# Softmax sums split after their transpose, and attention inputs moved out of the operand ring

### What does this kernel compute?

```python
# attention: B, H, S, D = 4, 8, 576, 64
scores = scale * q @ k.T
scores = where((rel >= 0) & (rel < 128), scores + slope[h] * -abs(rel), -1e9)
attn = exp(scores - max(scores))
attn = attn / (sum(attn, -1) + 1e-9)
x = (attn @ v).transpose(0, 2, 1, 3).reshape(2304, 512)
# routed layer: 8 experts, 512 -> 1024 -> 512
P = exp(x @ w_gate - max);  8 times: rows and columns of P normalised
x = sum over e of P[:, e:e+1] * (relu(x @ w1[e]) @ w2[e])
# gated layer: 512 -> 2048 -> 512
h = x @ w_in;  out = (h * cos(h)) @ w_out
```

### What does the change do?

The row sums get a second column that holds 1e-9, and one reduction adds the two. The reciprocals are transposed as they are (10 rows instead of 20) and the split in high and low parts is made afterwards, by VectorE from the transpose in PSUM, into partitions 0 to 9 and 32 to 41 of `den_turned`; the spreading matrix has 42 rows accordingly. `turn_den` goes ahead of the last `mix` of its block instead of behind it. `spread` and `den_turned` move behind `probs`; queries, keys and bias move from `ring` to rows of `y`. With this the slots of the first period are loaded in the loop over the last attention blocks, and P4 right behind it, ahead of the next weights.

```diff
-        sums = place("sums", [PART, 2, 2, QT_N], F32)[0]
-        rden = place("rden", [PART, 2, QT_N], F32)[0]
-        rden_parts = place("rden_parts", [PART, 2, 2, 2, QT_N], F32R)[0]
+        sums = place("sums", [PART, 2, 2, QT_N, 2], F32)[0]
+        den = place("den", [PART, 2, QT_N], F32)[0]
+        rden = place("rden", [PART, 2, 2, QT_N], F32)[0]
...
-        share = region(ring_at + P3 * slot_size, ring_at + P7 * slot_size)
-        q_raw = share("q_raw", [PART, 2, S], F32)
-        k_raw = share("k_raw", [PART, 2, S], F32)
-        share = region(ring_at + P7 * slot_size, ring_at + ring_size)
-        bias = share("bias", [PART, H, 2 * PART], F32)
         last_at = y_at + 4 * (ROWS - PAIR_ROWS) * DM
         share = region(y_at, last_at)
         vv = share("vv", [PART, 2, QT_N, 2, D], F32)
-        spread = share("spread", [4 * QT_N, QT_N, 2, D], F32R)
-        den_turned = share("den_turned", [4 * QT_N, PART], F32R)
+        q_raw = share("q_raw", [PART, 2, S], F32)
+        k_raw = share("k_raw", [PART, 2, S], F32)
+        bias = share("bias", [PART, H, 2 * PART], F32)
...
         probs = share("probs", [PART, 4, 2, 2 * PART], F32)
+        spread = share("spread", [LANES + 2 * QT_N, QT_N, 2, D], F32R)
+        den_turned = share("den_turned", [LANES + 2 * QT_N, PART], F32R)
...
+        FIRST = {12: (P1, P2), 13: (P5,), 14: (P6,), 15: (P3, P7)}
...
                 load_v(m)
                 if m == 5:
                     load_w2(0)
+                for i in FIRST.get(m, ()):
+                    if i == P1:
+                        sp.wait_ge(bias_ok, 1)
+                    load_slot(0, 0, i, built=0)
                 for n, q in PIECES.get(m, ()):
                     store_operand(n, q)
+            load_slot(0, 0, P4, built=0)
             load_w1(1)
-
-            sp.wait_ge(bias_ok, 1)
-            sp.wait_ge(scored, 3 * BLOCKS)
-            for i in (P1, P2, P6, P3, P5):
-                load_slot(0, 0, i, built=0)
-            for q in range(3, 5):
-                store_operand(1, q)
-            sp.wait_ge(biased, ALL)
-            load_slot(0, 0, P7, built=0)
-            load_slot(0, 0, P4, built=0)
-            for q in range(5, PRODUCTS):
+            for q in range(3, PRODUCTS):
                 store_operand(1, q)
...
-                nc.tensor.transpose(den_bank[0:4 * QT_N, 0:PART],
-                                    rden_parts[:, m % 2, :, :, :].rearrange("p s h t -> p (s h t)").bitcast(F32),
+                nc.tensor.transpose(den_bank[0:2 * QT_N, 0:PART], rden[:, m % 2, :, :].rearrange("p h t -> p (h t)"),
                                     ident[:, :]).then_inc(den_mm, 1)
...
                 if g == 0 and m:
+                    turn_den(m - 1)
                     mix(3 * m - 1)
-                    turn_den(m - 1)
...
-            nc.vector.memset(sums[:, :, :, :], 1.0).then_inc(sums_clear, 1)
+            nc.vector.memset(sums[:, :, :, :, 0:1], 1.0).then_inc(sums_clear, 1)
+            nc.vector.memset(sums[:, :, :, :, 1:2], 1.0e-9).then_inc(sums_clear, 1)
+            nc.vector.memset(den_turned[:, :].bitcast(F32), 0.0).then_inc(den_clear, 1)
+            dve.wait_ge(den_clear, 1)
...
             def divide(m):
                 dve.wait_ge(exped, (m + 1) * NG)
-                nc.vector.tensor_scalar(sums[:, m % 2, :, :], sums[:, m % 2, :, :], 1.0e-9, None, ALU.add).then_inc(den_ok, 1)
-                dve.wait_ge(den_ok, m + 1)
                 if m:
                     dve.wait_ge(rden_ok, m)
-                nc.vector.reciprocal(rden[:, :, :], sums[:, m % 2, :, :]).then_inc(rden_raw, 1)
-                dve.wait_ge(rden_raw, m + 1)
+                nc.vector.tensor_reduce(den[:, :, :], sums[:, m % 2, :, :, :], AX.X, ALU.add).then_inc(den_ok, 1)
+                dve.wait_ge(den_ok, m + 1)
                 if m >= 2:
                     dve.wait_ge(den_mm, m - 1)
-                nc.vector.tensor_copy(rden_parts[:, m % 2, 0, :, :], rden[:, :, :]).then_inc(rden_hi, 1)
-                dve.wait_ge(rden_hi, m + 1)
-                nc.vector.tensor_tensor(rden_parts[:, m % 2, 1, :, :], rden[:, :, :],
-                                        rden_parts[:, m % 2, 0, :, :].bitcast(F32), ALU.subtract).then_inc(rden_ok, 1)
+                nc.vector.reciprocal(rden[:, m % 2, :, :], den[:, :, :]).then_inc(rden_ok, 1)

             def den_copy(m):
                 dve.wait_ge(den_mm, m + 1)
                 if m:
                     dve.wait_ge(den_spread, m)
-                nc.vector.tensor_copy(den_turned[:, :], den_bank[0:4 * QT_N, 0:PART]).then_inc(den_in, 1)
+                nc.vector.tensor_copy(den_turned[0:2 * QT_N, :], den_bank[0:2 * QT_N, 0:PART]).then_inc(den_hi, 1)
+                dve.wait_ge(den_hi, m + 1)
+                nc.vector.tensor_tensor(den_turned[LANES:LANES + 2 * QT_N, :], den_bank[0:2 * QT_N, 0:PART],
+                                        den_turned[0:2 * QT_N, :].bitcast(F32), ALU.subtract).then_inc(den_in, 1)
```

More of the change, by code:

```diff
@@ L195, in build @@
         turned, turn_act, turn_dve = sem("turned"), sem("turn_act"), sem("turn_dve")
-        mixed, den_ok, rden_raw, rden_hi, rden_ok = sem("mixed"), sem("den_ok"), sem("rden_raw"), sem("rden_hi"), sem("rden_ok")
-        spread_ok, den_mm, den_in = sem("spread_ok"), sem("den_mm"), sem("den_in")
+        mixed, den_ok, rden_ok = sem("mixed"), sem("den_ok"), sem("rden_ok")
+        spread_ok, den_mm, den_hi, den_in, den_clear = sem("spread_ok"), sem("den_mm"), sem("den_hi"), sem("den_in"), sem("den_clear")
         den_spread, den_out, x_out = sem("den_spread"), sem("den_out"), sem("x_out")
@@ L485, in _ @@
             pool.wait_ge(consts, CONSTS)
[L486 to L489, removed]
+            rows = LANES + 2 * QT_N
+            parts = [ident[0:rows, at:at + 2 * QT_N].rearrange("r (h t) -> r t h", h=2).unsqueeze(3)
+                     .to_broadcast([rows, QT_N, 2, D]) for at in (0, LANES)]
+            nc.gpsimd.tensor_tensor(spread[:, :, :, :], parts[0], parts[1], ALU.add).then_inc(spread_ok, 1)
             nc.gpsimd.memset(wg_pad[:, :, :], 0.0).then_inc(const_step, 1)
@@ L740, in _ @@
             product(0, 0, 1)
+            turn_den(BLOCKS - 1)
             mix(ALL // 2 - 1)
-            turn_den(BLOCKS - 1)
             product(0, 0, 2)
@@ L800, in expo @@
                                                 bias=neg_max[0:nq, n % 4, j:j + 1], scale=-1.0,
-                                                accum_out=sums[0:nq, m % 2, h, t:t + 1])
+                                                accum_out=sums[0:nq, m % 2, h, t, 0:1])
                 last.then_inc(exped, 1)
@@ L820, in _ @@
             act.wait_ge(consts, CONSTS)
-            act.wait_ge(sums_clear, 1)
+            act.wait_ge(sums_clear, 2)
             nc.scalar.activation(sk_max[:, 3:4], ident[:, 0:1], ACT.Exp)
```

### What did one profiled run look like?

The page is one execution under the profiler, slowest core; times in us unless marked ns, Lnnn a source line. Parts: engine busy times, 40 slices in busy tenths (PEclk is TensorE's granted clock), DMA queues, the critical chain, the costliest instruction groups (busy, mean ns, idle before and its releaser), DMA issues.

```text
span 2038.3 us, 32727 instructions
## 1 busy us (share of the span) xinstructions
PE 2017.0 (99%) x10806; PEld 1799.3 (88%) x10806; DVE 1006.2 (49%) x2102; ACT 690.9 (34%) x1657; POOL 679.3 (33%) x643
## 2 busy tenths in 40 slices
PE   8999999999999999999999999999999999999999
PEld 6778888998998998998998989989989898998998
DVE  7874454553433434433433434434344357766766
ACT  6762121221221221222212212212212354655655
POOL 4454523141423222241414222231414597423210
PEclk9999999999999999999999999999999999999999
DMA  4576753554635545535546446445446578644644
GB/s 141 169 257 273 284 220 147 237 191 175 257 150 215 226 172 204 232 150 219 215 154 253 180 185 237 190 175 237 172 194 245 199 301 312 258 169 197 234 156 156
DMA packets 99146, 424.97 MB, mean 208 GB/s; under 512 B 28432, under 2 KB 28432, under 8 KB 93968
## 3 DMA queue, kind: packets, MB, share of 16 engines
q1 hardware_dynamic: 99088, 424.20, 54.3%
HBM read 386.42 MB, written 37.75 MB: 208 GB/s over the span
## 4 chain that ended last, share of the span: by engine, by line
PE 96%; DVE 3%; issue 1%; ACT 0%; POOL 0%; DVEq 0%; ACTq 0%; POOLq 0%
PE bank L652 33%; PE bank L669 31%; PE mix_bank L669 16%; PE mix_bank L652 9%; PE bank L577 2%; PE mix_bank L594 2%; PE bank L556 2%; PE bank L614 1%; DVE h_lo L1212 0%; PE bank L686 0%; DVE probs L972 0%; DVE rden_parts L997 0%; DVE h_turn L1198 0%; DVE bias L1042 0%; PE bank L725 0%
## 5 line engine op out<-in xcount | busy, mean ns | idle before, releaser
L652 PE MATMUL bank<-ring,w 128*128 128x384 f32 x3960 | 723.0, 335 | 4.8 <-issue 2.8
L652 PEld LDWEIGHTS bank<-ring,w 128*128 128x128 f32 x3960 | 690.7, 188 | 12.9 <-issue 4.6
L669 PE MATMUL bank<-w,h_hi 128*128 128x512 f32 x1920 | 592.7, 390 | 0.1
L830 ACT ACTIVATE h_turn<-bank 128x384 f32<-128x384 f32 x360 | 176.4, 490 | 1019.2 <-PE bank L652 1017.8
L669 PEld LDWEIGHTS bank<-w,h_hi 128*128 128x128 f32 x1920 | 359.2, 188 | 72.9 <-DVE h_lo L1212 0.5
L669 PE MATMUL bank<-w,h_lo 128*128 128x512 f32 x960 | 374.8, 390 | 0.0
L669 PE MATMUL mix_bank<-w,h_hi 128*128 128x512 f32 x960 | 297.1, 391 | 2.0 <-DVE h_lo L1212 2.0
L433 POOL CAST w<-raw 128x512 fp32r<-128x512 f32 x80 | 51.9, 649 | 619.6 <-PE bank L652 619.6
L1118 DVE SCALAR_TENSOR_TENSOR h_lo<-bank,h_hi 128x384 fp32r<-128x384 f32 x288 | 159.7, 555 | 155.9 <-ACT h_hi L835 151.4
L1141 DVE SCALAR_TENSOR_TENSOR y<-bank,route,y 128x512 f32 x168 | 120.4, 751 | 197.2 <-PE bank L669 195.7
L652 PE MATMUL mix_bank<-ring,w 128*128 128x384 f32 x1080 | 216.6, 334 | 0.0
(11 more groups left out here) (117 smaller groups left out, 1779.8 us busy)
## 6 DMA issues: line engine op xcount, KB each, us to landing
ring<-operands SPq DMA_DIRECT2D x420, 768.0 KB, 8.0
operands<-staged SPq DMA_DIRECT2D x42, 768.0 KB, 4.6
raw<-in_wA SPq DMA_DIRECT2D x20, 1024.0 KB, 10.4
raw<-in_wB SPq DMA_DIRECT2D x20, 1024.0 KB, 6.2
k_raw<-in_kT SPq DMA_DIRECT2D x16, 288.0 KB, 2.9
q_raw<-in_qT SPq DMA_DIRECT2D x16, 288.0 KB, 3.4
out<-y SPq DMA_DIRECT2D x18, 256.0 KB, 2.4
vv<-in_v SPq DMA_DIRECT2D x32, 128.0 KB, 2.8
```

The source lines that it names most:

```text
L652: last = nc.tensor.matmul(bank[4 * f + PRODUCT_BANK[i]][:, 0:TOK], w1[:, i, w, c, fs], ring[:, i, x, c, :], start=(c == 0 and s == 0 and i ...
L669: last = nc.tensor.matmul(bank[Y_BANK[SUB * j + n]][:, :], h[:, j, f, ns], w2[:, w, f, :], start=(f == order[0] and s == 0), stop=(f == or ...
L830: nc.scalar.activation(h_turn[:, j, f, :], bank[src][:, 0:TOK], ACT.Copy, scale=scale).then_inc(kept, 1)
```

### What were the times without the change?

| what | value |
|---|---|
| time, median of 3 runs | 2037.98 us (2035.59 to 2039.67) |
| profiled execution, its own time | 2040.11 us |
| its span | 2038.3 us |
| mean granted TensorE clock | 0.995 |
| TensorE matmuls busy | 2017.0 us (99%) |
| VectorE busy | 1006.2 us (49%) |
| ScalarE busy | 690.9 us (34%) |
| GpSimd busy | 679.3 us (33%) |
| DMA | 424.97 MB, mean 208 GB/s |

### What was expected?

TensorE was taken to bound attention and the hand-over, except in blocks where GpSimd works; 8.0 us from four long blocks, 1.2 us from a wait and about one from the first and last blocks, together 10 us, gave 2028 us (2021 to 2035).

### Faster or slower?

About level: a run takes 0.34% less time than it did.

The changed kernel takes 2030.12 us (median, 2028.54 to 2032.13) against 2037.98 us, a ratio of 0.9966 with a 95% interval of 0.9953 to 0.998. The profiled execution has a span of 2030.2 us at a mean granted clock of 0.997; TensorE is busy for 2008.9 us instead of 2017.0, VectorE for 996.9 instead of 1006.2, with the same 10806 matmuls.

What follows compares the result with a forecast made beforehand.

Steps and rivals of the forecast that it cites:

- What slowed the kernel before: Attention blocks with GpSimd working: the reciprocals' cast takes up to 1.6 us instead of 0.17; TensorE idles 1-2 us, its clock falls.
- The new steps stay hidden: Between turning and spreading: a cast and a subtraction reading PSUM, about 0.3 us each, plus a 20-to-10 reduction, should stay hidden.
- The stalls' worth: Attention: the four blocks over 7.9 us lose 8.0 us together; the first and last blocks give about one more.
- The early slot loads: Hand-over to the first product period: slots load before attention ends, so the 1.2 us wait ahead of its fifth product goes.
- The other side that was named: Attention: slot loads (5.4 MB) delay its loads, four 1 us waits, 5 us lost elsewhere, near 2043 us; chance of slower 0.04.
- The sum: Whole kernel: together 10 us gained, the other 1890 us unchanged, giving 2028 us; chance of faster 0.87.

### Why was the prediction right in direction and size, and where it missed?

**What slowed the kernel before: right, but named too narrowly.** The prediction blamed the small SBUF-to-SBUF cast of the reciprocals on VectorE, stretched from 0.17 to 1.6 us while GpSimd works, for waits of TensorE and the clock that fell behind them. The stretch ends with the GpSimd instruction that runs at the time: the cast of 1.61 us ended at 94.91 us, GpSimd's subtraction at 94.89. In three of the four long blocks this cast was most of the delay (1.5 to 1.6 us); in the fourth the 1e-9 addition was held for 1.19 us and the cast for 0.48, by two GpSimd instructions one after the other.

What decides is the length of the whole series, from the addition to the subtraction with the reciprocal between them. In the kernel before it took 0.83 us in blocks of 7.86 us and 2.2 to 2.5 us in the four long ones. One unread copy added to the changed kernel, held for up to 1.0 us, made reduction, copy and reciprocal 1.3 us long and the block 8.07 us instead of 7.83 (2030.97 us in all); an unread addition of two SBUF operands in its place made the three up to 1.6 us long and the block up to 8.29 us (2031.35 us in all). So about 1.1 us of such delay are hidden (an estimate from these lengths), and what goes beyond reaches TensorE: in the block of 9.01 us it waited 0.62 us for VectorE's copy of the last turned probabilities and 0.45 us soon after.

**The main cause of the gain is the removal of this series of small SBUF instructions, which GpSimd's instructions stretched: with the series put back, unread, into the changed kernel, the gain was gone (2040.12 us against 2037.96 us for the kernel before, ratio 1.0014, interval 0.9996 to 1.0032).** The series alone, without GpSimd, costs nothing: the stretches with GpSimd idle or nearly so were 7.82 to 7.83 us in that run too. No run took GpSimd's work away; that it is GpSimd that stretches the series rests on these stretches and on the ends that fall together.

The clock took more than the waits. The prediction had TensorE idle for one to two microseconds; it idles for 1.0 to 1.1 us in each of three of the four blocks, 3.1 us in sum, and the other 4.9 us are products that ran at a lower granted clock (0.84 and 0.69 in the middle two blocks). The clock did not fall behind every wait: in the run with the series put back it stayed at 1.00 behind blocks of 9.14 and 9.03 us. What decides that is not shown.

The Trainium skill's page "SBUF — State Buffer", section "Who interferes with whom", says that VectorE and GpSimd share one pair of SBUF ports as an exclusive lock, taken by copies, casts and scalar operations in the two-port modes and, on the read side, by an instruction with two SBUF inputs, but not by a `tensor_reduce`. The traces agree on each: cast up to 1.61 us, addition of 1e-9 up to 1.19 us, addition of two SBUF operands up to 1.54 us, reduction 0.17 us in every block.

**The new steps stay hidden: right.** The prediction put a reduction in place of the addition, and two PSUM-reading steps of about 0.3 us behind the turning, off TensorE's path. The reduction took 0.17 us and the two steps 0.28 us each, and a block without stalls takes 7.83 us or less instead of 7.86.

**The stalls' worth: right for the four blocks counted, too small for the rest.** The prediction took 8.0 us for four long blocks. Measured against 7.86 us, those were 9.01, 10.65, 10.90 and 8.96 us long, 8.1 us too long in sum, and in the changed kernel three of them are 7.82 to 7.83 us and the last 8.36. It allowed one microsecond for the first and last blocks; the first full stretch alone fell from 10.54 to 7.87 us (at a clock of 0.73 before, 1.00 after). With the series put back this stretch stayed at 7.87 us, so its cause is not settled. The start before that gave another 1.7 us, which may be chance, since kernels with the same start began at 19.2 to 20.7 us. Ahead of the last stretch the changed kernel led by 12.9 us instead of the 9 us that these terms foretold.

**The early slot loads: wrong, and this is the step that failed.** The prediction gave them 1.2 us of gain, the wait ahead of the first period's fifth product. That wait is gone, but the hand-over from attention to the first period took 15.6 us instead of 10.7: 4.9 us lost, not 1.2 won. The last block's v stood in the DMA queue behind stores of operands that GpSimd had not built yet; GpSimd in turn stood for up to 9.0 us until an earlier store had landed (7.8 us in the kernel before). TensorE waited 3.3 us and then ran at a clock of 0.67 in that stretch (0.85 before). Only a part belongs to the slot loads: with only the sums' part of the change (the split after the turning, and the turning ahead of the mix), and the slots loaded late as before, the hand-over took 12.97 us. Attention is quicker there while GpSimd and the DMA queue are not, so, as far as one trace of each kernel tells, 2.3 us of the 4.9 come from arriving early and 2.6 from the loads. In whole times the loads can't be told from nothing: put alone into the kernel before, they gave 2039.9 against 2037.11 us (ratio 1.0013, 0.9996 to 1.0031), and the sums' part alone gained as much as the whole change (ratios 0.9968 and 0.9966). With v moved ahead of the stores its wait vanished, but 2.1 us of waiting for the keys came up, and the kernel took 2030.62 us, which can't be told from 2030.12.

**The other side that was named**, slot loads that delay attention's own loads by four waits with 5 us lost elsewhere, was this kind of crowding. There was one such wait, of 3.3 us, in a hand-over that gave back 4.9 of the 12.9 us, so the time stayed well below the 2043 us named for that case.

**The sum.** 2028 us was foretold and 2030.12 us measured: 7.9 us of gain instead of 10. That it came so near is partly luck: two misses of about 4 and 6 us in opposite directions, more gain from the stalls and a loss at the hand-over, nearly cancelled in the total.

### What carries over to other kernels?

Where GpSimd streams over large tiles, a chain of tiny SBUF-to-SBUF instructions on VectorE can wait out one GpSimd instruction per link; look for instructions whose end falls on the end of a GpSimd instruction, and move them to PSUM sources or to reductions. Add up the whole series before judging it: a delay that stays under the slack of the engine behind it costs nothing. A gain on the critical path reaches only as far as the next engine or queue that was just in time: in an in-order DMA queue a load that is needed soon should not stand behind a store that waits for a slow producer. Judge an earlier load by what it stands in front of, not by the wait that it removes.

### What did the runs show of the hardware that was not expected?

- An addition of two 128x10 SBUF operands on VectorE was held up like a cast, to 1.54 us from 0.17, although the kernel before had shown its subtraction at 0.17 us in every block but the first (0.52 us). In the long blocks the cast ahead of it had waited until GpSimd changed instructions, so that the subtraction began just before the next one did (94.95 and 94.96 us).
- A reciprocal of 128x10 from SBUF was never held up (0.20 to 0.22 us in every block of all eight kernels), while casts next to it were.
- A short idle time did not always lower TensorE's granted clock: it stayed at 1.00 in and behind the blocks of 8.07 us with a held copy, and behind two blocks of 9.14 and 9.03 us with the series put back. Behind the block of 9.01 us of the kernel before it was 0.83 in the next, and behind the wait of 3.3 us the first 12 products took 1.55 us instead of 0.88.
